# VectorE takes a third low part of each expert's weights from GpSimd

### What is the reference?

```python
# experts: N, D, E, F = 1536, 512, 8, 1024
logits = x @ w_gate
expert_idx = np.argmax(logits, axis=1)
...
for e in range(E):
    mask = expert_idx == e
    ...
    xe = x[mask]
    h = np.maximum(xe @ w1[e], 0.0)
    ye = h @ w2[e]
    out[mask] = gate_w[mask, None] * ye
# dense layer: n_tokens, d_model, d_ff = 1536, 512, 2048
h = x @ w_in
sp = np.where(h > 20.0, h, np.log1p(np.exp(np.minimum(h, 20.0))))
g = h * np.tanh(sp)
return (g @ w_out).astype(np.float32)
```

### Which lines change?

VectorE makes the low parts of chunks 5, 6 and 7 of each expert (and of the dense layer's input weights), GpSimd those of chunks 0 to 4. Each load into a staging place waits for the engine that now frees it: for the next expert's chunk 0 that is GpSimd's chunk 4, for chunks 1, 2 and 3 VectorE's chunks 5, 6 and 7. TensorE waits for VectorE's first part before the third of eight steps of the down product and for all three before the fifth.

```diff
+    BY_POOL, BY_DVE = 5, 3
...
         def pool_chunks(q):
 
-            return CHUNKS if q in (0, E + 1) else CHUNKS - 2
+            return CHUNKS if q in (0, E + 1) else BY_POOL
...
         def chunks_before(q):
 
-            return CHUNKS + (q - 1) * (CHUNKS - 2)
+            return CHUNKS + (q - 1) * BY_POOL
...
-                elif c < STAGES - 2:
+                elif c < STAGES - BY_DVE:
                     act.wait_ge(w_ready, chunks_before(q - 1) + (c + STAGES + 1))
                 else:
-                    act.wait_ge(w_ready_v, q * 2 + (c + 1 - STAGES))
+                    act.wait_ge(w_ready_v, q * BY_DVE + (c + 1 - STAGES))
                 act.dma_start(stage[:, c % STAGES, :], src(c)).then_inc(w_loaded[c % STAGES], 16)
...
-                for c in range(CHUNKS - 2, CHUNKS):
+                for c in range(BY_POOL, CHUNKS):
                     dve.wait_ge(w_hi_done, ep * (2 * CHUNKS) + (par * CHUNKS + c + 1))
                     nc.vector.tensor_tensor(w_lo[nxt][:, c, :], stage[:, c % STAGES, :],
                                             w_hi[nxt][:, c, :].bitcast(F32), ALU.subtract).then_inc(w_ready_v, 1)
...
-            dve.sem_inc(w_ready_v, 2)
+            dve.sem_inc(w_ready_v, BY_DVE)
...
-                pe.wait_ge(w_ready, ep * (2 * (CHUNKS - 2)) + (par * (CHUNKS - 2) + CHUNKS - 2))
+                pe.wait_ge(w_ready, ep * (2 * BY_POOL) + (par * BY_POOL + CHUNKS - BY_POOL + KC))
...
-                pe.wait_ge(w_ready, ep * (2 * (CHUNKS - 2)) + (par * (CHUNKS - 2) + CHUNKS))
+                pe.wait_ge(w_ready, ep * (2 * BY_POOL) + (par * BY_POOL + CHUNKS))
                 down(par, range(1))
                 turn_h(g, 1)
-                down(par, range(1, FC // 2))
+                down(par, range(1, 2))
+                pe.wait_ge(w_ready_v, ep * (2 * BY_DVE) + (par * BY_DVE + 1))
+                down(par, range(2, FC // 2))
                 pe.wait_ge(ht_ready, g * 2 + 2)
-                pe.wait_ge(w_ready_v, ep * 4 + (par * 2 + 2))
+                pe.wait_ge(w_ready_v, ep * (2 * BY_DVE) + (par * BY_DVE + BY_DVE))
                 down(par, range(FC // 2, FC)).then_inc(y_done, 1)
...
-                    pe.wait_ge(w_ready_v, 2 * E + 2)
+                    pe.wait_ge(w_ready_v, BY_DVE * (E + 1))
```

### What did one profiled run look like?

The page is one execution under the profiler, slowest core; times in us unless marked ns, Lnnn a source line. Parts: engine busy times, 40 slices in busy tenths (PEclk is TensorE's granted clock), DMA queues, the critical chain, the costliest instruction groups (busy, mean ns, idle before and its releaser), DMA issues. The chain is left out here.

```text
span 868.9 us, 12293 instructions
## 1 busy us (share of the span) xinstructions
PE 811.5 (93%) x4247; PEld 661.3 (76%) x4248; DVE 575.3 (66%) x1076; ACT 334.9 (39%) x499; POOL 358.9 (41%) x281
## 2 busy tenths in 40 slices
PE   5999999998999999977999999778889999999994
PEld 5877777776777769855888888677778988988993
DVE  5766767768576626535665556458878778778774
ACT  1234334343333331233333333155455555545552
POOL 2444455655450003777655566034422322322323
PEclk9999999999899999988999999979999999999998
DMA  6223433244120005767666567341000000000000
GB/s 170 80 55 93 137 99 97 79 123 133 50 60 10 19 16 173 242 230 254 213 200 215 193 229 228 111 181 49 0 1 1 37 1 0 37 1 1 37 1 36
DMA packets 51423, 84.60 MB, mean 97 GB/s; under 512 B 17008, under 2 KB 23152, under 8 KB 51376
## 3 DMA queue, kind: packets, MB, share of 16 engines
q1 hardware_dynamic: 33200, 37.26, 14.7%
q10 hardware_dynamic: 15696, 38.61, 13.6%
q0 software_dynamic: 2480, 8.13, 2.6%
HBM read 59.59 MB, written 10.49 MB: 81 GB/s over the span
## 5 line engine op out<-in xcount | busy, mean ns | idle before, releaser
L584 POOL TENSOR_TENSOR w_lo<-stage,w_hi 128x1024 fp32r<-128x1024 f32 x56 | 132.9, 2397 | 92.9 <-ACT w_hi L722 86.9
L621 POOL TENSOR_TENSOR g_lo<-t_g,g_hi 128x384 fp32r<-128x384 f32 x64 | 65.4, 1021 | 196.5 <-ACT g_hi L765 196.5
L1188 PE MATMUL ps_o<-probs,v 128*65 128x384 f32 x384 | 141.1, 490 | 0.0
L722 ACT CAST w_hi<-stage 128x1024 fp32r<-128x1024 f32 x72 | 74.7, 1047 | 167.7 <-POOL w_lo L584 92.5
L673 ACT ACTIVATE probs<-ps_s 128x768 f32<-128x768 f32 x96 | 77.9, 811 | 134.9 <-PE ps_s L1177 134.9
L875 DVE TENSOR_REDUCE row_max<-ps_w 128x1 f32<-128x768 f32 x92 | 86.5, 954 | 49.2 <-PE ps_w L1235 49.0
L1473 PE MATMUL ps_in<-x_hi,w_hi 128*128 128x384 f32 x256 | 86.8, 339 | 1.5 <-DVE x_lo L1093 1.5
L1490 PE MATMUL ps_acc<-w_hi,g_hi 128*128 128x512 f32 x192 | 77.6, 404 | 11.2 <-ACT g_hi L765 8.5
L1473 PE MATMUL ps_in<-x_lo,w_hi 128*128 128x384 f32 x256 | 86.7, 339 | 0.0
L1473 PE MATMUL ps_in<-x_hi,w_lo 128*128 128x384 f32 x256 | 86.5, 338 | 0.0
L1188 PEld LDWEIGHTS ps_o<-probs,v 128*65 128x65 f32 x384 | 50.6, 138 | 39.2 <-issue 36.2
(11 more groups left out here) (212 smaller groups left out, 1752.6 us busy)
## 6 DMA issues: line engine op xcount, KB each, us to landing
stage<-in_moe_w_dram ACTq DMA_DIRECT2D x56, 512.0 KB, 3.9
zkq<-in_kq_dram SPq DMA_DIRECT2D x16, 384.0 KB, 3.3
q<-k SPq DMA_DIRECT2D x32, 192.0 KB, 3.4
x_in<-xb SPq DMA_DIRECT2D x17, 256.0 KB, 4.0
y_rows<-y_sb SPq DMA_DIRECT2D x16, 256.5 KB, 2.8
stage<-in_moe_w_dram SPq DMA_DIRECT2D x8, 512.0 KB, 4.5
stage<-in_moe_w_in_dram ACTq DMA_DIRECT2D x8, 512.0 KB, 4.8
stage<-in_moe_w_out_dram ACTq DMA_DIRECT2D x8, 512.0 KB, 4.3
```

The costliest lines, as they stand in the source:

```text
L584: nc.gpsimd.tensor_tensor(w_lo[par][:, c, :], stage[:, c % STAGES, :], w_hi[par][:, c, :].bitcast(F32), ALU.subtract).then_inc(w_ready, 1)
L621: nc.gpsimd.tensor_tensor(g_lo[s % 2][:], t_g[:], g_hi[s % 2][:].bitcast(F32), ALU.subtract).then_inc(g_ready, 1)
L722: nc.scalar.copy(w_hi[par][:, c, :], stage[:, c % STAGES, :]).then_inc(w_hi_done, 1)
L1188: ins = nc.tensor.matmul(ps_o[0:D + 1, a, 0:HALF], v1[h % 3][:, j, 0:D + 1], probs[j % 2][:, a * HALF:(a + 1) * HALF], start=(j == 0), sto ...
```

### How fast was the old version?

| what | before |
|---|---|
| median of three runs | 875.66 us (871.14 to 875.91) |
| the profiled execution | 870.95 us |
| its span | 868.9 us |
| TensorE (PE) busy | 811.5 us, 93% |
| VectorE (DVE) busy | 575.3 us, 66% |
| ScalarE (ACT) busy | 334.9 us, 39% |
| GpSimd (POOL) busy | 358.9 us, 41% |
| GpSimd's low parts of weights, 56 | 132.9 us, 2397 ns each |
| VectorE's low parts of weights, 16 | 1217 ns each (median) |

### Faster or slower?

The edit cost 1.2% of the run time.

The changed kernel takes 884.88 us, the median of four runs (884.31 to 887.02). The kernel before, timed beside it, takes 875.65 us (871.14 to 875.91). The ratio is 1.0122, 95% interval 1.0085 to 1.0159: slower by 1.2%, or 9.2 us.

A forecast was written before the change was run, and what follows sets the result against it. The prediction took TensorE to bound the expert stage. Five stalls (7 us) plus the end (4.5 us) less the gain near 390 us (1 us) made 10.5 us more, so 886 us, range 879 to 893.

The forecast's parts named there:

- That GpSimd's relief shortens nothing between full experts: Experts 3 to 7: GpSimd ends its low parts several microseconds before VectorE needs its own, so taking one away shortens nothing.
- Five stalls of 1.35 us, 7 us in all: At each of five changes of expert, a relu 1.75 us later, less 0.4 us slack, stalls TensorE 1.35 us.
- VectorE's run, forecast at 4.1 us: At each change of expert: VectorE's low parts with handing over, a load issue and a cast inside, 2.35 us before.
- the next relu comes 1.75 us later: At each change of expert: VectorE's longer run of low parts delays the following relu by 1.75 us.
- 4.5 us at the end, because the token rows' loads stand behind that cast: After the last expert: first token rows' loads wait for the cast, putting the first x_hi copy at about 568.5 us.
- a step that I priced as two casts alone: After the last expert: the two output weight casts, counted with issue and landing before the first x_hi copy, within 4.5 us.
- About 1 us gained near 390 us: Near 380 to 397 us: one GpSimd part less returns about 2 us, the later start takes 1.
- The way to the other side: Near 390 us GpSimd is the real limit: 7.5 us gained, end costs 2, about 872 us; faster by over 1%: 0.05.

### Why was the prediction right?

**The main cause.** The new wait on one staging place makes ScalarE's queue stand still until VectorE has finished its first low part, and VectorE's last low part needs a cast from behind that wait. With that wait alone put into the kernel before, and VectorE's work unchanged, the five changes between full experts take 160.6 us in place of 150.4, as they do in the changed kernel (160.5), and the kernel takes 891.54 us against 874.1. With the cast taken out from behind the wait and VectorE's third part kept, they take 154.7 us. So of the 10.1 us that the change adds there, 5.7 go with the order, and 4.4 stay with the third part, which lengthens VectorE's run from 2.35 to 3.49 us against a slack of 0.4 us. Of these 4.4 us, 3.2 are TensorE's waits for the relu; the other 1.1 are TensorE's busy time, which is longer by that much in every kernel with stalls (151.4 to 151.5 us against 150.35, and 153.0 in one execution at a lower clock), and why is not shown. Counted from the kernel before, the order alone costs 10.3 us, and the third part adds nothing to it. The two hide in each other: the wait for the cast covers the work of VectorE's second part.

That ScalarE cannot cast past a load that waits is seen in the 10.41 us of idle time before an expert's eighth cast; with the cast put ahead of that load it is done 6 us before VectorE's run begins. The Trainium skill, page "PSUM — Partial Sum Buffer", section "Engine vs sequencer instructions", says that the queues of ScalarE, VectorE and GpSimd are strict first-in, first-out; the trace agrees.

**The forecast, 886 us within 879 to 893, slower by over 1%: right.** The time is 884.88 us, the ratio 1.0122 (1.0085 to 1.0159), so that the slowdown may be a little under 1%. The sum was 7 + 4.5 - 1 = 10.5 us; the stretches of the two profiled executions give 10.1 + 4.1 - 2.5 = 11.7, the medians 9.2. That the sum came so near is in part luck: the stalls cost 3.1 us more than forecast, and the stretch near 390 us gave back 1.5 us more, mostly by the clock.

- *That GpSimd's relief shortens nothing between full experts: right.* In the kernel before, TensorE had no wait between 410 and 562 us that a faster GpSimd could have shortened. GpSimd's low parts fell from 132.9 to 115.2 us of work, and its idle time before them rose from 92.9 to 123.1 us.
- *Five stalls of 1.35 us, 7 us in all: right in mechanism, too small.* TensorE waited 9.0 us in five waits of 1.5 to 2.1 us, and the stretch grew by 10.1 us. VectorE's run, forecast at 4.1 us with the load and the cast inside it, took 3.9 to 4.1. The step that was short is "the next relu comes 1.75 us later": it came 2.0 to 2.6 us later (4.95 to 5.56 us after the scaling of the block before, where it was 2.93). The missing term is 0.34 to 0.82 us of issue time between VectorE's last low part and the relu, 2.6 us over the five changes, which is zero there both in the kernel before and when the three parts run back to back.
- *4.5 us at the end, because the token rows' loads stand behind that cast: right in size, and in cause not the only one.* From the last scaling to the dense layer's first matmul it was 4.1 us more (15.48 against 11.38), and the first x_hi copy came 3.6 us later after the last scaling; it waited 0.84 us for TensorE's transposes of the late rows. With the token rows' loads issued early again, only 1.9 us returned. Behind them hides a step that I priced as two casts alone: the second cast waits for the output weights' own load, which also waits for VectorE now, and which the kernel before had issued at 539.73 us. The trace shows that wait; no run moved this load alone.
- *About 1 us gained near 390 us, where expert 1's single block leaves little time for expert 2's weights: right.* The two waits there went from 5.80 and 5.63 us to 4.98 and 3.58 us, and a new one of 1.53 us came at the start of expert 1. In all TensorE stood idle 10.1 us in that stretch where it had been 11.4, a gain of 1.3 us; in the execution with the token rows' loads issued first, whose code is the same up to there, the gain is 1.2. The stretch itself fell by 2.5 us in the one and by 0.9 in the other; the difference lies mostly in the granted clock (below).
- *The way to the other side* had both waits near 390 us shrink to a third and stalls under 0.5 us. Neither happened; even with the cast and the token rows' loads put ahead of the wait, the five stalls were 0.6 to 0.7 us each.

What stays open: the kernel with only the cast moved measured 885.33 us, though its five changes took 5.7 us less than in the changed kernel. Its profiled execution lost 4.3 us before the experts begin, where nothing was changed, and 2.2 us before expert 2's first scaling, at a lower granted clock; whether its other runs did is not shown. The conclusions above rest on the stretches, and in the totals on the pair with the token rows early, 883.20 us without and 877.75 us with the cast moved.

### What carries over to other kernels?

When a buffer's release moves from one engine to another, look at what stands behind the wait in the queue that issues the refill: here one load's new wait held back a cast and three other loads, and at the five changes cost more than the work that was moved (5.7 us against 4.4). Issue a load that may wait long behind everything that doesn't depend on it; moving one cast and three loads ahead of it gave back 5.6 to 7.1 of the 9.2 us. Before relieving an engine, see whether anything waits for it at that place: GpSimd's 17.7 us fewer bought a shorter wait only at one expert out of eight.

### What did the runs show of the hardware?

**Issue time comes out of hiding.** At the five changes between full experts the relu followed at once after two or three low parts that ran back to back and waited for no cast in between. After a single low part that had waited for its cast it followed 0.34 us later, and 0.82 or 0.80 us later at every second expert, where the loop over pairs of experts turns back. Near 390 us, in the changed kernel, even a run of two parts did not hide it, one whose second part had to wait for a cast (394.35 to 395.39 us) that ended only in the middle of the run:

```profile
394.47 2.36 DVE L1082 TENSOR_TENSOR w_lo<-stage,w_hi 128x1024 fp32r<-128x1024 f32 x2 [3.88 <-ACT w_hi L723]
397.51 0.69 DVE L1062 TENSOR_SCALAR h_sb<-ps_h 128x512 f32<-128x512 f32 x1 [0.67 <-issue]
```

So in these rows it is the work that follows the last wait that hides the time, 1.2 to 1.4 us of it too little and 2.35 us enough. What VectorE does in that time shows as no busy time; that it is register loads and loop control is read from the code, not measured.

**VectorE and GpSimd shut each other out here.** In the kernel before, near 390 us (timeline of VectorE and GpSimd):

```profile
390.87 2.38 POOL L584 TENSOR_TENSOR w_lo<-stage,w_hi 128x1024 fp32r<-128x1024 f32 x1
391.40 2.95 DVE L1081 TENSOR_TENSOR w_lo<-stage,w_hi 128x1024 fp32r<-128x1024 f32 x1 [10.12 <-ACT w_hi L722]
```

In the changed kernel, at the same place:

```profile
389.37 1.23 DVE L1082 TENSOR_TENSOR w_lo<-stage,w_hi 128x1024 fp32r<-128x1024 f32 x1 [5.67 <-ACT w_hi L723]
389.43 3.40 POOL L585 TENSOR_TENSOR w_lo<-stage,w_hi 128x1024 fp32r<-128x1024 f32 x1 [0.47 <-ACT w_hi L723]
```

Whichever began second took longer: VectorE 2.95 us in place of 1.22, ending 1.10 us after GpSimd's end; GpSimd 3.40 in place of 2.4, ending 2.23 us after VectorE's. The Trainium skill, page "SBUF — State Buffer", section "Who interferes with whom", says that a VectorE instruction with two SBUF inputs contends with a GpSimd instruction that reads SBUF, and that the shared ports are an exclusive lock. The trace agrees: the second one's time after the other's end is nearly its full time alone.

**The same waits, another clock.** TensorE's busy time and granted clock in two stretches of the changed kernel (stretch, length, busy and count, granted clock, DMA share, GB/s; a granted clock of 1.00 is 2.4 GHz, 0.50 is 1.2 GHz):

```profile
400.00:410.00 10.00, 10.00 (x49) 1.00 0.73 243
440.00:465.00 25.00, 22.86 (x108) 1.00 0.58 191
```

And of the kernel with the token rows first, the same code up to there:

```profile
400.00:410.00 10.00, 10.00 (x43) 0.86 0.72 245
440.00:465.00 25.00, 22.86 (x102) 0.93 0.57 191
```

After waits of nearly the same length (3.58 and 3.69 us, then 2.14 us in both) one execution stayed at the full 2.4 GHz in these stretches and the other fell to 1.2 GHz for a few microseconds (granted clock 0.50 from 400 to 402 us and from 455 to 457 us). TensorE is busy 1.5 us longer with the same work up to expert 2's first scaling (the stretch is 62.09 us against 60.47) and 1.6 us longer over the five changes (161.98 against 160.46). Times of single runs may differ for that reason too; how much of the spread it makes is not shown.
